# A second feed-forward output layer in seven block products, transposed, with running sums in PSUM

**Profile.** How to read it: one execution, slowest core, us unless ns; L and a number is a source line. 1 busy time by engine, 2 the same in 40 slices (tenths; PEclk the granted TensorE clock), 3 DMA queues, 4 the chain that set the end, 5 groups by cost and what they waited for, 6 DMA issues and landing times.

```text
span 758.5 us, 13983 instructions
## 1 busy us (share of the span) xinstructions
PE 751.6 (99%) x5580; PEld 681.7 (90%) x5580; DVE 445.9 (59%) x769; ACT 307.9 (41%) x733; POOL 168.0 (22%) x209
## 2 busy tenths in 40 slices
PE   9999999999999999999999999999999999999998
PEld 7899999888888889999998888898988989889986
DVE  6877797777644734767665565664334465344433
ACT  4685656435433323433634434452222343222222
POOL 3986121211111434331345334200000000000000
DMA  8643433233120114212479445356322345223402
GB/s 290 224 159 101 147 118 110 93 112 103 49 79 5 40 55 124 84 44 91 133 265 367 170 153 213 134 189 249 118 98 98 113 163 197 98 97 114 168 11 83
DMA packets 42192, 99.73 MB, mean 131 GB/s; under 512 B 6768, under 2 KB 27248, under 8 KB 39056
## 3 DMA queue, kind: packets, MB, share of 16 engines
q1 hardware_dynamic: 42128, 98.84, 37.4%
HBM read 74.71 MB, written 24.12 MB: 130 GB/s over the span
## 4 chain that ended last, share of the span: by engine, by line
PE 95%; DVE 2%; DMA 1%; ACT 1%; issue 1%; POOL 0%; SPq 0%; ACTq 0%
PE mlp_ps L1205 10%; PE mlp_ps L1207 10%; PE mlp_ps L1206 10%; PE mlp_ps L1357 8%; PE mlp_ps L1359 8%; PE mlp_ps L1358 8%; PE att_ps L1378 6%; PE att_ps L1380 6%; PE att_ps L1379 6%; PE mlp_ps L1380 3%; PE mlp_ps L1379 3%; PE mlp_ps L1378 3%; PE att_ps L1277 2%; PE att_ps L1279 2%; PE att_ps L1278 2%; PE att_ps L1055 1%
## 5 line engine op out<-in xcount | busy, mean ns | idle before, releaser
L1205 PE MATMUL mlp_ps<-x_hi,wa_lo 128*128 128x288 f32 (+1 forms) x288 | 101.1, 351 | 0.1
L1207 PE MATMUL mlp_ps<-x_hi,wa_hi 128*128 128x288 f32 (+1 forms) x288 | 97.4, 338 | 0.0
L1206 PE MATMUL mlp_ps<-x_lo,wa_hi 128*128 128x288 f32 (+1 forms) x288 | 97.2, 337 | 0.0
L1655 ACT ACTIVATE h_last_a<-wa_raw 128x384 fp32r<-128x384 f32 x72 | 37.7, 524 | 104.7 <-DVE wa_raw L1996 104.1
L1994 DVE TENSOR_TENSOR wa_raw<-mlp_ps,h_raw 128x384 f32<-128x384 f32 x24 | 13.4, 556 | 80.4 <-PE mlp_ps L1359 51.8
L1205 PEld LDWEIGHTS mlp_ps<-x_hi,wa_lo 128*128 128x128 f32 x288 | 54.1, 188 | 5.6 <-DVE x_raw L1829 0.3
L2008 DVE TENSOR_TENSOR h_last_b<-wa_raw,h_last_a 128x384 fp32r<-128x384 f32 x72 | 44.6, 624 | 23.2 <-ACT h_last_a L1655 20.9
L1207 PEld LDWEIGHTS mlp_ps<-x_hi,wa_hi 128*128 128x128 f32 x288 | 54.0, 188 | 4.5
L1206 PEld LDWEIGHTS mlp_ps<-x_lo,wa_hi 128*128 128x128 f32 x288 | 54.2, 188 | 4.1
L1380 PE MATMUL att_ps<-wa_hi,h_last_a 128*128 128x512 f32 x132 | 52.3, 396 | 0.0
L1379 PE MATMUL att_ps<-wa_lo,h_last_a 128*128 128x512 f32 x132 | 52.1, 395 | 0.0
(11 more groups left out here) (226 smaller groups left out, 2069.1 us busy)
## 6 DMA issues: line engine op xcount, KB each, us to landing
u_even<-u_scratch SPq DMA_DIRECT2D x8, 1792.0 KB, 7.5
u_odd<-u_scratch SPq DMA_DIRECT2D x8, 1792.0 KB, 7.2
kq_in<-in_kq_whole SPq DMA_DIRECT2D x12, 608.0 KB, 5.5
u_scratch<-u_even SPq DMA_DIRECT2D x4, 1792.0 KB, 9.2
u_scratch<-u_odd SPq DMA_DIRECT2D x4, 1792.0 KB, 9.4
wa_raw<-in_w SPq DMA_DIRECT2D x6, 768.0 KB, 6.5
v_win<-in_v_band SPq DMA_DIRECT2D x12, 384.0 KB, 3.2
ws_raw<-in_w SPq DMA_DIRECT2D x18, 256.0 KB, 3.4
```

The lines of the kernel that those rows point to most:

```text
L1205: nc.tensor.matmul(ps, wlo, xhi, start=(n == 0), stop=False)
L1206: nc.tensor.matmul(ps, whi, xlo, start=False, stop=False)
L1207: last = nc.tensor.matmul(ps, whi, xhi, start=False, stop=(n == len(pairs) - 1))
L1655: nc.scalar.activation(g_tile(0, quad, part), g_raw[part], ACT.Copy).then_inc(g_hi_ready, 1)
```

**Timings so far.**

| | before |
|---|---|
| time, median of three runs | 761.04 us |
| the profiled execution: span | 758.5 us |
| TensorE matmuls busy | 751.6 us (99%), 5580 |
| VectorE busy | 445.9 us (59%) |
| ScalarE busy | 307.9 us (41%) |
| GpSimd busy | 168.0 us (22%) |
| GpSimd, one subtraction of 128x512 (L941) | 1288 ns |
| one load of 1792 KB from `u_scratch`, issue to landing | 7.5 us |
| chain that ended last, share of TensorE | 95% |
| granted TensorE clock over the span | 1.000 |

**Computes.**

```python
def _moe2_setup():
    n_tokens, d_model, d_ff = (2304, 512, 2048)
...
def _moe2_ref(x, w_in, w_out) -> np.ndarray:
    h = x @ w_in
    g = np.maximum(0.01 * h, h)
    return (g @ w_out).astype(np.float32)
```

**Patch.** The output layer of each quad is computed transposed (output columns on partitions, 384 tokens moving) and by seven block products for eight: 2 output halves by 2 token halves by 2 hidden tiles. The seven weight combinations are made and split during the first phases (`piece_*`, 16 pieces), stored in DRAM, and 1792 KB of them are loaded for each quad. The activation side needs four sums a quad, on GpSimd (`token_sums`), and seven high and seven low parts instead of four each. The seven products share three pairs of PSUM banks (`CHAINS`) that are summed over all quads of a chunk; after each product that doesn't end its chain, VectorE reads the pair of banks into a running sum in SBUF, with a plus or a minus by the parity of the quad (`read_chain`, four reads of 128x768 a quad). The order of products runs forward in one quad and backward in the next, so that each chain begins where it ended. At the end of a chunk the outputs are combined from banks and sums. The leaky activation becomes one ScalarE instruction (`Prelu`) per part. The output is stored transposed, and the host transposes the array it gets back.

```diff
+    for n in range(2 * NQ):
+        at = PIECE_AT + PIECE_EVERY * n
+        put(at, ("LP", n))
+        put(at + 1.5, ("PP", n))
+        put(at + 2.6, ("PH", n))
+        put(at + 3.1, ("PL", n))
+        put(at + PIECE_EVERY - 0.05 - 1.0, ("PS", n))
...
+CHAINS = ((0, 2), (4, 1), (3, 6, 5))
+FORWARD, BACKWARD, OPENING = (0, 4, 3, 2, 6, 1, 5), (5, 1, 2, 6, 4, 0, 3), (1, 5, 2, 4, 6, 0, 3)
+
+SUM_AFTER = {0: 0, 2: 0, 4: 1, 1: 1, 3: 2, 5: 3}
...
+            def load_second(quad):
+
+                if quad == 0:
                     sp.wait_ge(s_done, S_ALL)
-                if f == FIRST_O:
-                    sp.wait_ge(mlp_done, NG)
-                sp.dma_start(o_place(f)[2], v_out[f * P:(f + 1) * P, :]).then_inc(o_loaded[f], 16)
+                    sp.wait_ge(piece_stored, 32 * 2 * NQ)
+                if quad >= 2:
+                    sp.wait_ge(l2_done, NP * (quad - 1))
+                sp.dma_start(w2_buf[quad % 2].bitcast(F32), w_dram[quad % NQ]).then_inc(w2_loaded[quad % 2], 16)
...
+            def piece_sum(n):
+
+                def add(k, to, a, b, op):
+                    nc.gpsimd.tensor_tensor(piece[:, to], piece[:, a], piece[:, b], op).then_inc(piece_sums, 1)
+
+                pool.wait_ge(piece_loaded, 32 * (n + 1))
+                add(0, 3, 7, 6, ALU.add)
+                add(1, 4, 0, 7, ALU.subtract)
+                pool.wait_ge(piece_sums, 4 * n + 1)
+                add(2, 2, 3, 0, ALU.subtract)
+                pool.wait_ge(piece_sums, 4 * n + 3)
+                add(3, 5, 1, 2, ALU.subtract)
...
+            def piece_low(n):
+                pool.wait_ge(piece_hi_ready, n + 1)
+                nc.gpsimd.tensor_tensor(piece_lo[:, 0:NP], piece[:, 0:NP], piece_hi[:, :].bitcast(F32), ALU.subtract
+                                        ).then_inc(piece_split, 1)
...
+            def token_sums(quad):
+
+                y00, y11, y01, y10 = g_raw[quad % 2]
+                pool.wait_ge(g_raw_ready, 4 * quad + 3)
+                if quad:
+
+                    pool.wait_ge(g_split, NP * quad)
+                nc.gpsimd.tensor_tensor(t_raw[:, 0], y11, y01, ALU.subtract).then_inc(t_sums, 1)
+                nc.gpsimd.tensor_tensor(t_raw[:, 1], y01, y00, ALU.subtract).then_inc(t_sums, 1)
+                pool.wait_ge(t_sums, 4 * quad + 1)
+                nc.gpsimd.tensor_tensor(t_raw[:, 2], t_raw[:, 0], y00, ALU.add).then_inc(t_sums, 1)
+                pool.wait_ge(g_raw_ready, 4 * quad + 4)
+                pool.wait_ge(t_sums, 4 * quad + 3)
+                nc.gpsimd.tensor_tensor(t_raw[:, 3], y10, t_raw[:, 2], ALU.subtract).then_inc(t_sums, 1)
...
-            def outputs(quad, k):
+            def outputs(quad, step):
 
                 c, q = divmod(quad, NQ)
-                tt = TILES[k]
-                half, t = divmod(tt, NTT // 2)
-                if k in (0, NTT // 2):
-                    pe.wait_ge(g_split, 4 * quad + (3 if k == 0 else 4))
-                if k == 0 and c == 0:
-                    pe.wait_ge(o_split, 4 * (q + 1))
-                if q == 0 and c:
-                    pe.wait_ge(out_evac_dve if k % 2 else out_evac_act, NTT // 2 * (c - 1) + k // 2 + 1 + CREDIT)
-                ps = l2_bank(tt)
-                for i in range(2):
-                    f = 2 * q + i
-                    hi, lo, _ = o_place(f)
-                    ghi, glo = (g_tile(low, quad, PARTS.index((i, half)))[:, t * P:(t + 1) * P] for low in (0, 1))
-                    nc.tensor.matmul(ps, glo, hi, start=(f == 0), stop=False)
-                    nc.tensor.matmul(ps, ghi, lo, start=False, stop=False)
-                    last = nc.tensor.matmul(ps, ghi, hi, start=False, stop=(f == NF2 - 1))
+                n = second_order(quad)[step]
+                i = chain_of(n)
+                if step == 0:
+                    pe.wait_ge(w2_loaded[quad % 2], 16 * (quad // 2 + 1))
+                pe.wait_ge(g_split, NP * quad + G_ORDER.index(n) + 1)
+                opens = begins_chain(quad, n)
+                if not opens:
+                    read = read_before(quad, step)
+                    if q == NQ - 1 and read == 3:
+                        pe.wait_ge(final, FINALS * c + 3)
+                    else:
+                        pe.wait_ge(chain_read, reads_to(quad, read + 1))
+                elif q == 0 and c:
+
+                    pe.wait_ge(final, FINALS * (c - 1) + (4, 5, 6)[i])
+                elif quad == 0 and i == 2:
+                    wait_evacuated(("M", NG - 2))
+                    wait_evacuated(("M", NG - 1))
+                whi, wlo = w2_part(quad, n)
+                ghi, glo = (g_tile(low, quad, n) for low in (0, 1))
+                for m in range(2):
+                    ps = chain_bank(i, m)
+                    nc.tensor.matmul(ps, wlo[:, m], ghi, start=(opens and q == 0), stop=False, skip_group_check=True)
+                    nc.tensor.matmul(ps, whi[:, m], glo, start=False, stop=False, skip_group_check=True)
+                    last = nc.tensor.matmul(ps, whi[:, m], ghi, start=False, stop=True, skip_group_check=True)
                 last.then_inc(l2_done, 1)
...
+            def piece_high(n):
+                act.wait_ge(piece_sums, 4 * (n + 1))
+                nc.scalar.activation(piece_hi[:, :], piece[:, 0:NP], ACT.Copy).then_inc(piece_hi_ready, 1)
...
+            def leaky(quad, part):
+
+                if part == 3:
+                    act.wait_ge(l1_done, NP * (quad + 1))
+                    if quad >= 2:
+                        act.wait_ge(g_split, NP * (quad - 1))
+                    elif quad == 1:
+                        act.wait_ge(mlp_done, NG)
+                    src = l1_bank(quad, 0)
                 else:
-
-                    act.wait_ge(y_stored[0], 16 * NY // 2 + CREDIT)
-                nc.scalar.activation(leak, l1_bank(quad, 0), ACT.Copy, scale=0.01).then_inc(leak_done, 1)
...
+                    act.wait_ge(added, 3 * quad + part + 1)
+                    src = g_raw[quad % 2][part]
+                nc.scalar.activation(g_raw[quad % 2][part], src, ACT.Prelu, alpha=0.01).then_inc(g_raw_ready, 1)
...
-                if quad:
-
-                    dve.wait_ge(g_hi_ready, 4 * (quad - 1) + part + 1)
-                nc.vector.tensor_tensor(g_raw[part], l1_bank(quad, odd), p_copy[i], ALU.add).then_inc(added, 1)
-                dve.wait_ge(added, 3 * quad + part + 1)
-                nc.vector.scalar_tensor_tensor(g_raw[part], g_raw[part], 0.01, g_raw[part], ALU.mult, ALU.max
-                                               ).then_inc(g_raw_ready, 1)
-
-            def leaky(quad):
-
-                dve.wait_ge(leak_done, quad + 1)
-                if quad:
-                    dve.wait_ge(g_hi_ready, 4 * quad)
-                nc.vector.tensor_tensor(g_raw[3], l1_bank(quad, 0), leak, ALU.max).then_inc(g_raw_ready, 1)
-
-            def g_low(quad, part):
-                dve.wait_ge(g_hi_ready, 4 * quad + part + 1)
-                nc.vector.tensor_tensor(g_tile(1, quad, part), g_raw[part], g_tile(0, quad, part).bitcast(F32),
+                if quad >= 2:
+
+                    dve.wait_ge(t_sums, 4 * (quad - 1))
+                    dve.wait_ge(g_split, NP * (quad - 1))
+                elif quad == 1:
+                    dve.wait_ge(mlp_done, NG)
+                nc.vector.tensor_tensor(g_raw[quad % 2][part], l1_bank(quad, odd), p_copy[i], ALU.add).then_inc(added, 1)
...
+            def read_chain(quad, i):
+
+                c, q = divmod(quad, NQ)
+                step = READS[quad][i]
+                n = second_order(quad)[step]
+                total, ps = chain_sum[:, sum_after(quad, n)], chain_bank(chain_of(n))
+                dve.wait_ge(l2_done, NP * quad + step + 1)
+                if q:
+                    dve.wait_ge(chain_read, reads_to(quad, 0))
+                    nc.vector.tensor_tensor(total, total, ps, ALU.subtract if quad % 2 else ALU.add).then_inc(chain_read, 1)
+                else:
+                    if c:
+                        dve.wait_ge(final, FINALS * c if i else FINALS * (c - 1) + 6)
+                    nc.vector.tensor_copy(total, ps).then_inc(chain_read, 1)
+
+            def ended(c, i):
+
+                quad = NQ * (c + 1) - 1
+                dve.wait_ge(l2_done, NP * quad + second_order(quad).index(CHAINS[i][-1]) + 1)
+
+            def sum_difference(c):
+
+                dve.wait_ge(chain_read, reads_to(NQ * (c + 1) - 1, 3))
+                nc.vector.tensor_tensor(chain_sum[:, 3], chain_sum[:, 3], chain_sum[:, 2], ALU.subtract).then_inc(final, 1)
...
+            def output_base(c):
+                ended(c, 0)
+                dve.wait_ge(sums_apart, c + 1)
+                if c:
+                    dve.wait_ge(out_stored, 16 * 4 * c)
+                nc.vector.tensor_tensor(o_stage[:, 2], chain_bank(0), chain_sum[:, 1], ALU.subtract).then_inc(final, 1)
+
+            def second_difference(c):
+                quad = NQ * (c + 1) - 1
```

(189 more changed lines are left out.)

261 lines of the change are left out of this document (132 added, 129 removed).

**Effect.** The edit cost 7.8% of the run time.

The changed kernel takes 819.58 us (median of four runs, 818.95 to 822.09) against 760.95 us for the kernel before on the same chip: a ratio of 1.0777, 95% interval 1.0763 to 1.0792, 58.6 us slower. The profiled execution took 819.6 us and its span is 817.5 us.

A forecast was written before the change was run, and what follows sets the result against it. The prediction took TensorE as the bound where the change acts. It summed 761 - 25 (saving) + 3 (first chunk) + 6 (chunk ends) + 5 (end) = 750 us, stated as 748 for overlapping delays, range 738 to 760.

The forecast's parts named there:

- the sentence: First phases: the weight pieces add little; no size was given and no term entered the sum.
- The forecast's saving: Output layer: seven products take 7.35 us a quad instead of 8.4, about 25 us less over 24 quads.
- no idle time, as forecast: Ordinary quad of 14.7 us: the work of VectorE, ScalarE and GpSimd all fits, and no stall is expected.
- the first chunk: VectorE's low parts of input weights delay the third output product's low part about 1 us every second quad: 3 us.
- the chunk ends: After each of the first two chunks, VectorE has over 16 us queued in a 14.7 us quad: 6 us together.
- the end: Tail: last products wait for GpSimd's sums, chain reads and two differences, then sums of 0.95 us follow: 5 us.
- overlap: Some of the delays should overlap, so the sum of 750 us was stated as 748 us.
- 0.56 us everywhere: VectorE, each quad: three adds and seven low parts of 0.56 us, within about 9.4 of 14.7 us.
- The rival: VectorE read queued behind adds awaiting TensorE holds TensorE 1.3 us every quad, 31 us, about 770 us; slower overall: 0.10.

**Why the prediction was wrong.**

The forecast was 748 us, with a range of 738 to 760; the kernel took 819.58 us, against 760.95 us before. The direction was wrong, by two steps of different size. Below, the second layer is the second feed-forward, which runs in three chunks of eight quads, and a quad is two tiles of its hidden columns.

**The main cause: the preparation of the weights, which I dismissed in a sentence.** The new layer needs its weights combined and split ahead of time, in 16 pieces, while the phases before it run. The forecast said that these pieces add little to the first phases, with no term in the sum and no reason. They delayed the start of the second layer from 372.8 to 424.1 us, 51.3 of the 58.6 us by which the kernel is slower. With two pieces prepared instead of sixteen the start came back to 379.7 us and the time fell to 777.5 us. By busy time the sentence would pass (a piece is 0.95 us of ScalarE, four sums of 0.46 us and a subtraction of 2.1 us of GpSimd): with all that work kept and the transfers left out the start was 385.1 us, only 5.4 us later than with two pieces, and with all transfers kept and the engines' work left out 381.0 us. What it leaves out is the chain through one buffer. A piece is loaded, summed, rounded, subtracted and stored, and the next load waits for the store: 15.4 us a piece. Without the transfers the pieces came 13.0 us apart, at the pace that the rest of the kernel keeps. The difference over fifteen intervals is 36.2 us, close to the 38 us that neither work nor transfers cost alone. When a piece is late ScalarE stands ahead of its 0.95 us instruction (72.1 us in all), and what is behind it in the queue starts late too: the high part of the first feed-forward's activations, VectorE's low part, and TensorE for 24.8 us in three waits. Those three waits came to nothing with two pieces, 1.3 us without the transfers and 0.2 us without the work. In all, TensorE was idle for 38.0 us more in the first phases than before, and took 13.3 us longer over the same matmuls, at a mean granted clock of 0.94 against 1.00.

The Trainium skill, in "Trainium Kernel Development and Optimization", section "Best Practices", asks to double-buffer so that transfers overlap with computation. The runs show the price of a single buffer: delays of about 1.3 us by the transfers and 5.4 us by the work, each measured alone, became 44.4 us together. That a second buffer would take it back is not shown, as no run with one was made.

**The smaller cause: the second layer gave back all that its matmuls saved.** The forecast's saving holds: a seven-product output layer is 42 matmuls at one start every 0.175 us, 7.35 us a quad instead of 8.4, and in the stretches inside the second and third chunks TensorE has no idle time, as forecast. That is 25.2 us less work, so the layer should have fallen from 385.7 to 360.5 us. It took 393.4 us: 33 us came back, where I had counted 3 us for the first chunk, 6 for the chunk ends and 5 for the end, 14 in all, and took 2 off for overlap. Place by place:

- First chunk: 3 us forecast, 12.9 us of idle TensorE measured, and a mean granted clock of 0.97 on top: 588 matmuls took 107.1 us, where one start every 0.175 us would make 102.9. I had one late low part in every second quad. In the trace VectorE stood for the high parts of the input weights, which stood for GpSimd's sums of them and for their load, and GpSimd's activation sums shared that queue. Those stands of VectorE stayed (17.7 against 19.7 us) when the activation sums were left out, while TensorE's idle time there fell by 8.5 us.
- Chunk ends: 6 us forecast for two, 7.2 us of idle measured.
- The end: from the last input product to the last instruction 18.6 us, against 12.0 us before, with 1.05 us less to multiply. The loss is 7.7 us, where I had 5. With the first chunk's idle time and slower pace (12.9 and 4.2 us) and the chunk ends it makes 32 of the 33 us.
- The price of two instructions beside each other was missed. I took VectorE's subtraction of 128x384 at 0.56 us everywhere. Where GpSimd ran one of its sums it took 1.36 us, and its mean over the largest group of 72 was 803 ns against 624 ns before. With GpSimd's four sums a quad left out (and two pieces prepared) the second layer fell to 381.0 us, from 393.4 to 396.8 us in four kernels with them. With the sums made but used by nothing it took 394.6 us. So about 12 to 16 us of the 33 came from GpSimd being at work, not from a product that waits for a sum.

The Trainium skill states in "SBUF — State Buffer", section "Who interferes with whom", that a VectorE instruction with two inputs in SBUF contends with a GpSimd instruction that reads SBUF, and that one with at most one SBUF input, outside the two-port modes, doesn't. The traces agree on both: the subtractions from SBUF rose from 0.55 to 1.36 us beside a sum, while VectorE's reads of PSUM banks into a running sum, with one input in SBUF, had a mean of 0.95 us over 81 of them, and one that ran within a GpSimd instruction of 2.08 us took 0.94 us (kernel with the sums unused):

```profile
763.17 2.08 POOL L1162 TENSOR_TENSOR wa_raw<-wa_raw 128x768 f32<-128x768 f32 x1 [1.88 <-DVE wa_raw L2176]
...
763.48 0.94 DVE L2176 TENSOR_TENSOR wa_raw<-wa_raw,mlp_ps 128x768 f32<-128x768 f32 x1
```

The other 17 to 21 us of the 33 are not settled one by one. With the adding reads of the banks cut from 768 to 16 columns the layer fell by 4 to 7 us, so VectorE's load is part of it; 8.4 us of idle stay in the tail even without the sums, in a row of combinations of 0.95 us each and the transfers behind them. And no run tells whether GpSimd's harm in the first chunk is more the slower VectorE or its queue, in which weight sums stand behind activation sums.

**The rival** I named for a slower kernel, a read of VectorE that holds TensorE by 1.3 us in every quad (770 us), isn't what happened: the stretches inside the second and third chunks have no such stall. Its 770 us was near what the second layer's losses would give by themselves, but by another mechanism. Had the first phases cost nothing, the kernel would still have been at about 768 us, 819.6 - 51.3, by the other losses.

**What to carry to other kernels.**

Work that is moved "off the critical path" into idle engines must be priced as a round trip, not as busy time: sum the load, each engine's step and the store through one buffer, and compare it with the distance between the places that it is given. Where it is longer, as here with 15.4 us against 13.0, the queues that it passes through stand, and what is behind it goes late, however short the instruction. When a change takes work off the bounding engine and gives it to the others, look at how full the next one becomes in a quiet stretch (VectorE went from 38% to 68%) and at what runs beside it: what comes on top at a start, a chunk end or the tail then shows in full.

**What the runs showed of the hardware.**

**VectorE beside GpSimd.** The two engines slowed each other, though neither waited for a result of the other. In the changed kernel (timeline: start us, us, engine and instruction) around a sum of GpSimd:

```profile
490.54 1.02 POOL L1150 TENSOR_TENSOR wa_raw<-wa_raw,wo_raw 128x384 f32<-128x384 f32 x1
...
490.87 1.78 DVE L2105 TENSOR_TENSOR u_odd<-u_sums,u_odd 128x1024 fp32r<-128x1024 f32 x1 [2.92 <-ACT u_odd L1764]
...
491.71 1.82 POOL L1153 TENSOR_TENSOR wa_raw<-wo_raw,wa_raw 128x384 f32<-128x384 f32 x1
...
492.57 1.37 DVE L2164 TENSOR_TENSOR h_last_b<-wo_raw,h_last_a 128x384 fp32r<-128x384 f32 x1
```

The first subtraction shares no buffer with the sum beside it; the second reads the same activations. The same subtractions of VectorE take 1.22 and 0.55 us with GpSimd idle, and the last sum of GpSimd 1.15 us at other places.

**The granted clock after idle time.** It was 1.000 over the whole span before. After, TensorE was busy for 33.19 of the 50 us from 100 to 150 us, and its mean granted clock was 0.81 there:

```profile
100.00:150.00 50.00, 33.19 (x449) 32.06 (x447) 22.53 (x45) 17.91 (x54) 21.21 (x26) 0.81 0.49 147
```

After TensorE's wait of 4.5 us that ended at 107.3 us the matmuls of 288 columns started every 0.24 us until 113.4 us, and every 0.13 us from then on: the lower and the higher of the two levels, 1.2 and 2.4 GHz. An idle spell thus cost more than its own length. Over the whole span the mean granted clock was 0.964.
